# Low parts and sums of the later weights moved from VectorE to GpSimd, their high parts and the x2 sums re-placed within the h tiles

## The edit

GpSimd makes the low part of each of the 8 units of a block and the four weight sums. ScalarE makes a unit's high part just after the turns of the tile instead of at the end of the step, in steps 2, 3, 4, 6, 8, 10, 11, 12 (before 2, 3, 6, 7, 10, 11, 12, 14). The x2 sums are cut in halves of 512 columns, and stand on VectorE between the product g and its low part. The order of SyncE's stores and loads follows. Outside the loop, the first four low parts of the last stage's tiles are made between the additions of the last group before it, and three sums come two tiles later.

```diff
-UNIT_AT = {2: 0, 3: 1, 6: 2, 7: 3, 10: 4, 11: 5, 12: 6, 14: 7}
-SUM_AT = {7: 0, 10: 1, 11: 2, 12: 3}
+UNIT_AT = {2: 0, 3: 1, 4: 2, 6: 3, 8: 4, 10: 5, 11: 6, 12: 7}
-T_AT = {2: 0, 3: 1, 6: 2, 7: 3}
+T_AT = {1: 0, 2: 1, 3: 2, 4: 3, 5: 4, 8: 5, 11: 6, 12: 7}
...
             def store_sum(t, n):
-                sp.wait_ge(x2_sums, 4 * pair + n + 1)
+                sp.wait_ge(x2_sums, 8 * pair + 2 * n + 2)
...
                 store_unit(ready_group, 1)
+                store_unit(ready_group, 2)
                 if odd:
                     store_sum(t, 1)
-                store_unit(ready_group, 2)
+                store_unit(ready_group, 3)
+                load_v(t + 1, 2)
+                load_kq(t + 1, 3)
+                store_unit(ready_group, 4)
                 if odd:
                     store_sum(t, 2)
-                load_v(t + 1, 2)
-                load_kq(t + 1, 3)
-                store_unit(ready_group, 3)
+                store_unit(ready_group, 5)
+                store_unit(ready_group, 6)
+                load_v(t + 1, 3)
+                store_unit(ready_group, 7)
...
+            def group_sum(t, n):
+                out, x, y, op = SUMS[n]
...
+                nc.gpsimd.tensor_tensor(group_raw[:, out, :], group_raw[:, x, :], group_raw[:, y, :], op
+                                        ).then_inc(group_sums, 1)
+            def group_unit_lo(t, u):
+                pool.wait_ge(unit_hi, UNITS * (t - 2) + u + 1)
+                nc.gpsimd.tensor_tensor(unit[:, 1, :], group_raw[:, UNIT_RAW[u], :], unit32[:, 0, :], ALU.subtract
+                                        ).then_inc(unit_lo, 1)
+            def group(t):
+                for u in range(4):
+                    group_unit_lo(t, u)
+                group_sum(t, 0)
+                group_sum(t, 1)
+                group_unit_lo(t, 4)
+                group_sum(t, 2)
+                group_unit_lo(t, 5)
+                group_sum(t, 3)
+                group_unit_lo(t, 6)
+                group_unit_lo(t, 7)
+            with pool.Fori(1, LAST // 2) as q:
+                group(2 * q)
+                group(2 * q + 1)
...
                     count_turns(t, f)
+                    if parity and f in UNIT_AT:
+                        group_unit_hi(t, UNIT_AT[f])
...
-                    if parity and f in UNIT_AT:
-                        group_unit_hi(t, UNIT_AT[f])
...
             def x2_sum(t, q, n):
-                b11, b21 = x2_even[:, 0:2, :], x2_even[:, 2:4, :]
-                b12, b22 = out_st[:, 0:2, :], out_st[:, 2:4, :]
-                if n == 0:
+                k, before = n % 2, 8 * q - 8
+                b11, b21, b12, b22 = x2_even[:, k, :], x2_even[:, 2 + k, :], out_st[:, k, :], out_st[:, 2 + k, :]
+                if n < 2:
...
                     times_cos(t, f)
+                    if parity == ODD and f in T_AT:
+                        x2_sum(t, q, T_AT[f])
                     g_split_lo(t, f)
...
-                    if parity == ODD and f in T_AT:
-                        x2_sum(t, q, T_AT[f])
-                    if parity and f in UNIT_AT:
-                        group_unit_lo(t, UNIT_AT[f])
-                    if parity and f in SUM_AT:
-                        group_sum(t, SUM_AT[f])
...
+                    last = gr == GROUPS3 - 1
                     add_u2(gr)
                     add_c11(gr)
                     u11(i)
+                    if last:
+                        tile_split_lo(0)
                     add_v(gr)
+                    if last:
+                        tile_split_lo(1)
...
-                if e < TILES4:
+                if 4 <= e < TILES4:
                     tile_split_lo(e)
-                if e == 3:
+                if e == 5:
                     u_t3(4 * BLOCK_PAIRS - 1)
```

More of the change, by code:

```diff
@@ L655, in _ @@
             nc.gpsimd.memset(half_pi[:], math.pi / 2).then_inc(const_ready, 1)
+            def group_sum(t, n):
+                out, x, y, op = SUMS[n]
+                m = 4 * (t - 2) + n
+                if n == 0:
+                    pool.wait_ge(unit_lo, UNITS * (t - 2) + 4)
+                else:
+                    pool.wait_ge(group_sums, m)
+                nc.gpsimd.tensor_tensor(group_raw[:, out, :], group_raw[:, x, :], group_raw[:, y, :], op
[18 more added lines that the diff above has]
+                group(2 * q + 1)
         @block.tensor
@@ L1368, in times_cos @@
                 nc.vector.tensor_tensor(g, r, hid[:, f % 2, :], ALU.mult).then_inc(g_done, 1)
-            def group_sum(t, n):
-                out, x, y, op = SUMS[n]
-                m = 4 * (t - 2) + n
-                if n == 0:
[L1375 to L1384, removed]
             def x2_sum(t, q, n):
-                b11, b21 = x2_even[:, 0:2, :], x2_even[:, 2:4, :]
-                b12, b22 = out_st[:, 0:2, :], out_st[:, 2:4, :]
-                if n == 0:
+                k, before = n % 2, 8 * q - 8
+                b11, b21, b12, b22 = x2_even[:, k, :], x2_even[:, 2 + k, :], out_st[:, k, :], out_st[:, 2 + k, :]
+                if n < 2:
                     dve.wait_ge(x2_sb, KT * t)
@@ L1393, in x2_sum @@
                     nc.vector.tensor_tensor(b11, b12, b11, ALU.subtract).then_inc(x2_sums, 1)
-                elif n == 1:
-                    dve.wait_ge(x2_sums, 4 * q - 3)
+                elif n < 4:
+                    dve.wait_ge(x2_sums, before + k + 1)
                     nc.vector.tensor_tensor(b12, b22, b12, ALU.subtract).then_inc(x2_sums, 1)
-                elif n == 2:
-                    dve.wait_ge(x2_sums, 4 * q - 2)
+                elif n < 6:
+                    dve.wait_ge(x2_sums, before + k + 3)
                     dve.wait_ge(x2_stored, 16 * KT + 4 * 16 * q - 2 * 16)
@@ L1401, in x2_sum @@
                 else:
-                    dve.wait_ge(x2_sums, 4 * q - 1)
+                    dve.wait_ge(x2_sums, before + k + 5)
                     nc.vector.tensor_tensor(b21, b21, b22, ALU.subtract).then_inc(x2_sums, 1)
@@ L1453, in _ @@
                 a_times_b(f)
[L1454 to L1459, removed]
+                if f in (1, 2):
+                    for n in range(4 * f - 4, 4 * f):
+                        x2_sum(LAST + 1, BLOCK_PAIRS, n)
                 if f == 5:
@@ L1560, in u_t4, with tile_split_lo @@
                 nc.vector.tensor_tensor(a[2], a[1], res_b[3], ALU.subtract).then_inc(ut4_done, 1)
+            def tile_split_lo(e):
+                dve.wait_ge(tile_hi, e + 1)
+                split_lo(parts4[e % PARTS4][:, 1, :], raw4[e % RAW4], parts4_32[e % PARTS4][:, 0, :], tile_lo)
             for j in range(2):
@@ L1615, in _ @@
                     u11(i)
+                    if last:
+                        tile_split_lo(0)
                     add_v(gr)
+                    if last:
+                        tile_split_lo(1)
                     add_c22(gr)
                     add_u3(gr)
+                    if last:
+                        tile_split_lo(2)
                     u22(i)
                     add_c12(gr)
+                    if last:
+                        tile_split_lo(3)
                     u12(i)
@@ L1628, in _ @@
                         u_t4(i)
-            def tile_split_lo(e):
-                dve.wait_ge(tile_hi, e + 1)
-                split_lo(parts4[e % PARTS4][:, 1, :], raw4[e % RAW4], parts4_32[e % PARTS4][:, 0, :], tile_lo)
             def add_y(e):
```

## What the kernel has to compute

```python
# q, k, v: 8 x 8 heads x 576 x 64, in chunks of 64
scores = scale * (q_c @ k_c.T); attn = softmax(scores); x = attn @ v_c     # 4608 tokens x 512
h = x @ moe_w_in                                                          # 512 -> 2048
x2 = (h * np.cos(h)) @ moe_w_out                                          # 2048 -> 512
a, b = x2 @ moe2_w1, x2 @ moe2_w2                                         # 512 -> 1024
y = ((a * b) @ moe2_w3) @ moe2_w_out                                      # 1024 -> 512
```

## Baseline

| | before |
|---|---|
| time, median of 3 runs | 1511.04 us |
| time of the profiled execution | 1510.23 us |
| span of the profiled execution | 1508.4 us |
| TensorE matmul busy | 1449.0 us (96%) |
| VectorE busy | 1055.1 us (70%) |
| ScalarE busy | 676.4 us (45%) |
| GpSimd busy | 0.7 us, 7 instructions |
| chain that ended last | PE 54%, DVE 23%, ACT 12%, issue 9%, DMA 1% |

### One profiled run, no edit

One profiled execution on the slowest core, in us unless ns is written; L12 is line 12 of the kernel. 1 busy time (PEld: TensorE's weight loads), 2 busy tenths in 40 slices (PEclk: granted clock), 3 DMA queues, 4 the chain that ended last, 5 costly groups with the idle time before them and its releaser, 6 DMA issues.

```text
span 1508.4 us, 22215 instructions
## 1 busy us (share of the span) xinstructions
PE 1449.0 (96%) x8400; PEld 1170.2 (78%) x8400; DVE 1055.1 (70%) x1712; ACT 676.4 (45%) x1130; POOL 0.7 (0%) x7
## 2 busy tenths in 40 slices
PE   7899999998998999989999989999999999999998
PEld 5778788876776877767777768887888888878887
DVE  6577766767776676766677765537797979757775
ACT  5566655556555555556555543311111111134442
POOL 0000000000000000000000000000000000000000
PEclk9999999999999999999999999999999999999999
DMA  8521111223323214232132235463252525868774
GB/s 300 189 85 56 54 38 56 91 77 114 111 93 107 99 51 166 79 113 92 71 119 103 99 143 195 168 215 120 101 186 99 194 98 195 289 218 276 245 248 140
DMA packets 91238, 207.10 MB, mean 137 GB/s; under 512 B 8944, under 2 KB 10992, under 8 KB 90352
## 3 DMA queue, kind: packets, MB, share of 16 engines
q1 hardware_dynamic: 86640, 195.07, 37.2%
q10 hardware_dynamic: 4480, 10.49, 1.9%
HBM read 121.63 MB, written 83.89 MB: 136 GB/s over the span
## 4 chain that ended last, share of the span: by engine, by line
PE 54%; DVE 23%; ACT 12%; issue 9%; DMA 1%; ACTq 0%; DVEq 0%; SPq 0%
PE banks L662 18%; PE banks L664 18%; PE banks L663 18%; DVE g_buf L1368 5%; DVE r_buf L1353 5%; DVE r_buf L1351 4%; ACT r_buf L1013 3%; ACT hidden_parts L949 3%; ACT x_raw L985 3%; DVE r_buf L1356 3%; DVE x_parts L1268 1%; DVE stats L1293 1%; DVE stats L1304 1%; DVE ready_unit L1268 1%; DVE raw L1378 1%
## 5 line engine op out<-in xcount | busy, mean ns | idle before, releaser
L662 PE MATMUL banks<-x_parts,weights 128*128 128x512 f32 x868 | 350.0, 403 | 18.5 <-DVE x_parts L1268 15.4
L663 PE MATMUL banks<-x_parts,weights 128*128 128x512 f32 x868 | 340.0, 392 | 0.0
L664 PE MATMUL banks<-x_parts,weights 128*128 128x512 f32 x868 | 340.0, 392 | 0.0
L662 PE MATMUL banks<-hidden_parts,weights 128*128 128x512 f32 x692 | 271.3, 392 | 0.2
L663 PE MATMUL banks<-hidden_parts,weights 128*128 128x512 f32 x692 | 270.2, 391 | 0.0
L664 PE MATMUL banks<-hidden_parts,weights 128*128 128x512 f32 x692 | 270.0, 390 | 0.0
L662 PEld LDWEIGHTS banks<-x_parts,weights 128*128 128x128 f32 x868 | 163.6, 188 | 67.1 <-DVE x_parts L1268 20.0
L1013 ACT ACTIVATE r_buf<-r_buf,half_pi 128x512 f32<-128x512 f32 x144 | 104.3, 724 | 231.3 <-DVE r_buf L1356 230.9
L664 PEld LDWEIGHTS banks<-x_parts,weights 128*128 128x128 f32 x868 | 163.7, 189 | 35.3
L663 PEld LDWEIGHTS banks<-x_parts,weights 128*128 128x128 f32 x868 | 164.1, 189 | 31.4
L1268 DVE TENSOR_TENSOR hidden_parts<-g_buf,hidden_parts 128x512 fp32r<-128x512 f32 x144 | 99.7, 692 | 107.5 <-ACT hidden_parts L949 107.5
(11 more groups left out here) (132 smaller groups left out, 1735.3 us busy)
## 6 DMA issues: line engine op xcount, KB each, us to landing
ready_weights<-ready_unit SPq DMA_DIRECT2D x48, 512.0 KB, 2.7
kq_buf<-kq SPq DMA_DIRECT2D x34, 512.0 KB, 4.7
weights<-ready_weights SPq DMA_DIRECT2D x32, 512.0 KB, 3.3
x_raw<-u_ops SPq DMA_DIRECT2D x56, 256.0 KB, 3.6
raw<-u_ops SPq DMA_DIRECT2D x56, 256.0 KB, 3.6
x_raw<-x_ops SPq DMA_DIRECT2D x19, 512.0 KB, 4.0
v_buf<-vT SPq DMA_DIRECT2D x34, 256.0 KB, 3.8
weights<-ready_weights ACTq DMA_DIRECT2D x16, 512.0 KB, 6.0
```

Of the source, the lines that this page charges most:

```text
L662: nc.tensor.matmul(out, w_h, x_h, start=first, stop=False)
L663: nc.tensor.matmul(out, w_h, x_l, start=False, stop=False)
L664: return nc.tensor.matmul(out, w_l, x_h, start=False, stop=last)
```

## Measured

Run time stayed within half a per cent, up by 0.34%.

The changed kernel took 1514.36 us (median of 18 runs, 1512.31 to 1517.23), the kernel before 1509.53 us in the runs beside it (18 runs, 1506.5 to 1512.47). The ratio is 1.0034 with a 95% interval of 1.0026 to 1.0042: slower by about 5 us. The profiled execution has a span of 1510.8 us against 1508.4.

The account below looks back on a forecast made before the run. The prediction took the VectorE and ScalarE chain through each h tile, more than TensorE, to bound the first stage. From 1511 us it took 6 in the loop and 2.5 at the last stage's start: 1502.5 us, range 1482 to 1522.

Parts of the forecast that it names:

- The chain through VectorE and ScalarE sets the end of the first stage: First stage: waits through each h tile run almost wholly over VectorE and ScalarE between 440 and 560 us, more than TensorE.
- 50 us leave VectorE, and about 8 us per block leave the chain: Loop, six blocks: 48 low parts and 24 weight sums of 0.69 us leave VectorE; about 8 us per block leave the chain.
- A gain of 6 us in the loop, after an allowance for GpSimd beside VectorE: Loop: 6 us gained; if each of 72 GpSimd operations held VectorE 0.69 us, the 50 us removed would be given back.
- The way named as the strongest to the other side: Loop: each GpSimd operation holds VectorE about 1 us, 72 us in all; store waits add 1 us per block; time 1524 us.
- 65 us: Loop: 50 us of work removed from VectorE and 15 us of x2 sums hidden, set against GpSimd's holding.
- A store that queues after two loads delays unit 2's high part: Step 4: unit 2's high part follows unit 1's at once, ahead of the sine, behind that store; no separate size given.
- The x2 sums hide behind g's high part: Loop: twelve wide x2 sums of 1.22 us each on VectorE hide in ScalarE's time for g's high part.
- 2.5 us at the last stage's start: Last stage's start: the earlier low part saves most of a 3.3 us wait, 2.5 us.
- 34 us at most to be had from waits: First stage: TensorE waits 18.4 us for the softmax and 15.4 us for x's low part, the most a shorter chain returns.

## Review

### Why the prediction was wrong

The prediction was a gain of 8.5 us, to 1502.5 us; the change lost about 5 us (1514.36 against 1509.53 us). The time lies inside the range of 1482 to 1522 us, but on the other side of the kernel before, to which a chance of 0.25 was given.

The main cause: GpSimd's 72 operations, moved off VectorE, run when VectorE comes to the second and third step of an h tile's angle, and a step that meets one is held until the GpSimd operation is over: 43 second and 22 third steps. The second step's mean rose from 692 to 961 ns and the third's from 427 to 576 ns over 144 tiles, 60.1 us of stretch on the path that sets the first stage's end, against some 50 us of work taken off it. With the same work on VectorE again, in the gaps where it waits for ScalarE, the kernel took 1451.07 us; with GpSimd's operations cut to 8 columns 1451.33 us. So the loop of blocks 2 to 7 gained 50 us from the new places (622.9 to 573.3 us, GpSimd idle) and lost 58 us to GpSimd working beside VectorE (573.3 to 631.3 us).

Point by point:

- *The chain through VectorE and ScalarE sets the end of the first stage.* Right, though "almost wholly" said too much: between 440 and 560 us of the kernel before, the two engines have 73% of the chain, "issue" 18% and TensorE 7%. When it got shorter, TensorE's waits for it fell from 36 to 2 us, and with them the loop's time.
- *50 us leave VectorE, and about 8 us per block leave the chain.* Right as amounts: at their new places on VectorE the same operations took 49.3 us. But where an operation stands counts for more than its length: the same 49.3 us in VectorE's gaps left the loop as short as when nearly all of the work was left out, 8.3 us per block below the kernel before.
- *A gain of 6 us in the loop, after an allowance for GpSimd beside VectorE.* This is the step that failed. The loop became 8.4 us longer (622.9 to 631.3 us). The prediction worked out that 0.69 us of holding per operation would give the 50 us back, and then took a gain all the same, with no number for the hold in its sum and no row for how long a GpSimd operation is. It is 1.33 us for a low part and 1.61 us for a sum, and the hold came to 60.1 / 72 = 0.83 us per operation. It had also named only the one step that reads two SBUF operands; the third step, which reads one, was held too and has 21.4 of the 60.1 us. The way named as the strongest to the other side, about 1 us of holding each, was the true case in kind. Its 1524 us had too much holding, and 6 us of store waits that did not come; with the measured hold and without those waits the same sum gives 1506 us, 8 us under the measured time. It counted 65 us as gone; with nothing held all the rest of the change was worth some 60 us (spans of 1508.4 and 1448.7 us).
- *A store that queues after two loads delays unit 2's high part.* Not so: ScalarE waited 1.8 us for stores in all in the changed kernel. It did become true, at 75.9 us, when the low part was put at the end of the step on VectorE.
- *The x2 sums hide behind g's high part.* Not isolated by a run. Odd blocks, which have them, took 105.4 us before and 105.7 after on average, even blocks 102.3 and 104.7 (from the starts of their first angle steps), which fits a gain in the odd ones but does not show it.
- *2.5 us at the last stage's start.* Right as far as the trace shows: the 3.3 us wait is gone, and the time behind the loop fell by 4.1 us, which no run divides further.
- *34 us at most to be had from waits.* Too low: with the work on VectorE in its gaps the kernel took 1451.07 us against 1506.59 us for the kernel before beside it. From the profiled execution of the one to that of the other TensorE's idle time fell by 38 us (59.4 to 21.1), and its busy time for the same 8400 matmuls by 21 us (1449.0 to 1427.6). So a wait can cost more than its idle time. Behind 2.08 us of waiting at one block's start before, the granted clock was 0.50 for about 3 us, the lower of TensorE's two levels (1.2 GHz), and the matmuls came 0.43 us apart instead of 0.23. The kernel before has six such stretches ahead of its end, the 1451 us kernel none; the mean granted clock was 0.993 and 1.000, which is some 10 of the 21 us (an estimate: 0.7% of 1508 us). Not every wait was followed by one: behind 2.91 us at another block's start the clock stayed at 1.00.

With ScalarE's high part put back at the end of the step, and GpSimd's work unchanged, the kernel took 1477.26 us and the stretch was 13.2 us: with another place alone the same GpSimd work gave a 2% gain on the kernel before (ratio 0.9797). What stays open is how the remaining 26 us to 1451 us divide between that stretch and the high part's place in front of the turns.

### What to carry to other kernels

Work taken off a busy engine is only gone if the other engine can run beside it, which was not so here: ask what the first engine does at the moment when the moved work will run, and look whether its steps become longer in the trace, since here the hold-up showed as busy time and not as a wait. Before moving work to a slower engine, look for gaps of the loaded engine in its own chain; here 0.79 us of waiting for the sine took a 0.69 us operation at no cost. And when one side of a hand-over moves (the high part earlier), the other side (low part, store) has to move with it: here ScalarE waited 75.9 us for stores when it did not.

### What the runs showed of the hardware

- GpSimd's subtraction of 128x512 float32 took 1.29 us where undisturbed (0.69 on VectorE), 1.87 times as long; at 8 columns it took 0.22 us on average. The Trainium skill ("GPSIMD Engine Reference", section "Elementwise — side-by-side cycle accounting") gives 1.96 times for an addition of 2048 columns; the trace is near it.
- A VectorE operation with two SBUF operands (L1388) and the fast one-operand step (L1391, 427 ns) were held by a running GpSimd operation: the first ended 0.54 to 0.56 us after it, 43 times of 43, the second 0.28 to 0.29 us after it, 22 times of 22. A second step that began in the last 0.10 to 0.12 us of a GpSimd operation kept its 0.69 us (30 times, in the run with the late high part). Operations that read a bank of PSUM and at most one SBUF operand kept their 0.68 to 0.69 us beside it (the first angle step 37 times and the softmax's steps, in the same run). The Trainium skill says the same ("SBUF — State Buffer", section "Who interferes with whom"): VectorE operations with two SBUF inputs contend with a GpSimd operation that reads SBUF, those with one at most do not, outside the modes that use both of VectorE's ports; in such a mode whichever issues first has the shared ports for the whole instruction. The trace agrees, and shows the other side too: the 18 of GpSimd's sums that began while a second step was running took 1.62 to 1.74 us, and the six shortest of the run with the late high part 1.30 us.
